# GpSimd scales the exponents of windowed attention, and ten heads take q and k whole

**Trace summary.** The page is one execution under the profiler, slowest core; times in us unless marked ns, Lnnn a source line. Parts: engine busy times, 40 slices in busy tenths (PEclk is TensorE's granted clock), DMA queues, the critical chain, the costliest instruction groups (busy, mean ns, idle before and its releaser), DMA issues.

```text
span 921.7 us, 14295 instructions
## 1 busy us (share of the span) xinstructions
PE 894.9 (97%) x5032; PEld 802.1 (87%) x5032; DVE 521.8 (57%) x1285; ACT 370.1 (40%) x998; POOL 178.4 (19%) x187
## 2 busy tenths in 40 slices
PE   6788999999999999999999999999999999999998
PEld 4667989889899898989989889899898898998996
DVE  5987787786543454743626827636368267264331
ACT  5666655555242233613506416224165153251320
POOL 4665733332031400000005220000033200000000
PEclk9878999999999999999999999999999999999999
DMA  6466545451131124132124342321242333303102
GB/s 189 154 196 214 163 133 186 128 180 51 57 109 58 53 82 140 46 115 92 58 82 136 92 152 78 115 92 45 82 137 90 115 128 94 113 1 114 58 30 74
DMA packets 58326, 97.46 MB, mean 106 GB/s; under 512 B 8816, under 2 KB 29456, under 8 KB 58256
## 3 DMA queue, kind: packets, MB, share of 16 engines
q1 hardware_dynamic: 54224, 80.03, 27.2%
q10 hardware_dynamic: 4032, 16.52, 5.7%
HBM read 72.85 MB, written 23.67 MB: 105 GB/s over the span
## 4 chain that ended last, share of the span: by engine, by line
PE 83%; DVE 5%; DMA 5%; POOL 3%; issue 2%; ACT 1%; SPq 1%; DVEq 0%; POOLq 0%
PE bank L1146 31%; PE bank L1128 19%; PE bank L1081 11%; PE bank L1090 11%; PE bank L1063 4%; PE bank L1031 3%; PE bank L1048 3%; DMA stage<-w 3%; POOL wc_lo L569 2%; DMA acc_dram<-acc 1%; PE bank L1071 1%; DVE probs L860 1%; DVE sums_eps L874 1%; ACT w_hi L600 0%; DVE acc L813 0%
## 5 line engine op out<-in xcount | busy, mean ns | idle before, releaser
L1128 PE MATMUL bank<-xc_hi,wc_hi 128*128 128x384 f32 x504 | 170.2, 338 | 2.6 <-ACT snap L633 2.4
L1128 PE MATMUL bank<-xc_hi,wc_lo 128*128 128x384 f32 x504 | 169.3, 336 | 0.0
L1146 PE MATMUL bank<-w_hi,hs_hi 128*128 128x512 f32 x432 | 168.3, 390 | 1.0 <-DVE hs_lo L805 1.0
L1128 PE MATMUL bank<-xc_lo,wc_hi 128*128 128x384 f32 x504 | 169.2, 336 | 0.0
L1146 PE MATMUL bank<-w_hi,hs_lo 128*128 128x512 f32 x432 | 168.4, 390 | 0.0
L1146 PE MATMUL bank<-w_lo,hs_hi 128*128 128x512 f32 x432 | 168.3, 390 | 0.0
L633 ACT ACTIVATE snap<-bank 128x384 f32<-128x384 f32 x108 | 52.9, 489 | 229.3 <-PE bank L1128 229.1
L813 DVE SCALAR_TENSOR_TENSOR acc<-bank,share,acc 128x512 f32<-128x512 f32 x54 | 40.4, 748 | 138.8 <-PE bank L1146 138.8
L569 POOL TENSOR_TENSOR wc_lo<-stage,wc_hi 128x256 fp32r<-128x256 f32 x36 | 28.2, 810 | 433.4 <-DVE w_sums L762 433.4
L1128 PEld LDWEIGHTS bank<-xc_hi,wc_hi 128*128 128x128 f32 x504 | 95.1, 189 | 6.0 <-ACT snap L633 3.9
L805 DVE SCALAR_TENSOR_TENSOR hs_lo<-snap,hs_hi 128x384 fp32r<-128x384 f32 x108 | 63.5, 588 | 60.4 <-ACT hs_hi L643 58.8
(11 more groups left out here) (87 smaller groups left out, 1485.2 us busy)
## 6 DMA issues: line engine op xcount, KB each, us to landing
stage<-w SPq DMA_DIRECT2D x128, 128.0 KB, 2.7
qk_raw<-qk ACTq DMA_DIRECT2D x28, 576.0 KB, 4.2
acc_dram<-acc SPq DMA_DIRECT2D x54, 256.0 KB, 2.0
acc<-acc_dram SPq DMA_DIRECT2D x54, 256.0 KB, 2.9
xs<-x_dram SPq DMA_DIRECT2D x16, 768.0 KB, 5.2
inv_bc<-inv_dram SPq DMA_DIRECT2D x32, 144.0 KB, 3.0
x_dram<-x SPq DMA_DIRECT2D x4, 1152.0 KB, 6.1
out<-acc SPq DMA_DIRECT2D x18, 256.0 KB, 2.0
```

Source lines behind the costliest of these rows:

```text
L1128: last = pe.matmul(ps[:, 0:GROUP], wt[:, w], xt[:, at], start=first and k == 0 and m == 0, stop=k == HALF_K - 1 and m == 2, skip_group_che ...
L1146: last = pe.matmul(y_later[t % 2][:, :], ht[:, h], wt[:, f * DM:(f + 1) * DM], start=at == 0 and m == 0, stop=at == FT - 1 and m == 2)
```

**Starting point.**

| | before |
|---|---|
| time, median of 3 runs (lowest to highest) | 920.53 us (919.77 to 922.25) |
| profiled execution, its time | 923.48 us |
| its span | 921.7 us |
| PE busy, share of the span | 894.9 us, 97% |
| DVE busy | 521.8 us, 57% |
| ACT busy | 370.1 us, 40% |
| POOL busy | 178.4 us, 19% |

**Reference program.**

```python
scores = scale * np.matmul(q, k.transpose(0, 1, 3, 2))    # 4 batches, 8 heads, 576 positions, 64 columns
mask = (rel >= 0) & (rel < 128)
scores = np.where(mask, scores + bias[None], -1000000000.0)
scores = scores - np.max(scores, axis=-1, keepdims=True)
attn = np.exp(scores)
attn = attn / (np.sum(attn, axis=-1, keepdims=True) + 1e-09)
attn_out = np.matmul(attn, v)
x = np.ascontiguousarray(attn_out.transpose(0, 2, 1, 3)).reshape(B * S, H * D)   # 2304 x 512
p = domain_probs / (domain_probs.sum(-1, keepdims=True) + 1e-09)
for e in range(4):
    h = np.maximum(x @ w1[e], 0.0)             # 512 x 1024
    out += p[:, e:e + 1] * (h @ w2[e])         # 1024 x 512
```

**Modification.** GpSimd multiplies each unit's exponents by the reciprocal of their sums, in place, before they are transposed; the turn, the copy and the way of the reciprocals through DRAM go, and VectorE copies the products with v without a factor. Ten heads instead of two take q and k whole, their units on alternate halves of TensorE's rows; q and k are loaded twice over the partitions for every head. The experts begin at step 10 of 34. The exponents have three buffers instead of two. TensorE runs eight products on zeros at the start, v comes padded in one transfer, and the reciprocals and outputs of a step stand at the end of VectorE's step.

```diff
-SLOTS = [(0, 1), (2, 3), (4,)]
+
+
+SLOTS = [(0, 2), (1, 3), (4,)]
+BANK_OF = {u: b for b, units in enumerate(SLOTS) for u in units}
...
-ALONE = HEADS + 3
-STEPS = NHEAD + 3
+ALONE = HEADS + 2
+STEPS = NHEAD + 2
...
-GROUP_STEPS += [[min(HEADS * r + 7 + k, STEPS - 2) for k in range(KT)] for r in range(1, BESIDE + 1)]
+GROUP_STEPS += [[min(HEADS * r + 6 + k, STEPS - 2) for k in range(KT)] for r in range(1, BESIDE + 1)]
...
-for _j, _n in enumerate([0, 1, 2, 1, 2, 1, 2, 1, 2, 2, 2, 4, 4, 4, 4]):
+for _j, _n in enumerate([0, 1, 2, 1, 2, 1, 2, 2, 2, 2, 4, 4, 4, 5]):
...
-RAW = 2
+RAW = ALONE
 QKBUFS = 3
-
-
-def attention_experts(nc, qk, va, vb, dp, w1, w2, out):
+PBUFS = 3
+
+IDLE = 8
...
-            rows = DH if n < RAW else P
-            eng.dma_start(qk_raw[n % QKBUFS][0:rows, :], qk[n:n + 1, 0:rows, :].rearrange("a d s -> (a d) s"))\
+            eng.dma_start(qk_raw[n % QKBUFS][:, :], qk[n:n + 1, :, :].rearrange("a d s -> (a d) s"))\
...
             for n in range(QKBUFS):
                 load_qk(sp, n)
-            sp.wait_ge(v_zeroed, VBUFS)
+            sp.dma_start(share[:, :], dp).then_inc(dp_in, 16)
             load_v(0)
+            load_v(1)
+            load_qk(sp, QKBUFS)
...
             def q_low(n):
 
                 need(pool, k_lo_done, n - RAW)
+                for u in range(UNITS):
+                    pool.wait_ge(scaled[u], n - 2)
...
+            def scale(n):
+
+                pool.wait_ge(rows_set, PBUFS)
+                for u in range(UNITS):
+                    pool.wait_ge(inv_done, n + 1)
+                    tile = probs[n % PBUFS][:, PCOL[u]:PCOL[u + 1]]
+                    pool.tensor_scalar(tile, tile, inv[n % 2][:, u:u + 1], None, ALU.mult).then_inc(scaled[u], 1)
...
                 for c in FIRST_CHUNKS.get(j, ()):
                     weights_lo(c)
+                if live(j):
+                    scale(j)
...
+                for u in chain(*SLOTS):
+                    act.wait_ge(scores_read[BANK_OF[u]], n + 1)
...
+            dve.memset(pt[:, 0:P], 0.0).then_inc(idle_set, 1)
...
-                need(dve, pt_ready[1], n - 1)
+                need(dve, pt_ready[1], n - PBUFS + 1)
...
-                need(dve, inv_turned, n)
-                dve.reciprocal(inv[:, :], sums_eps[:, :]).then_inc(inv_done, 1)
-
-            def keep_inv(n):
-                dve.wait_ge(inv_turned, n + 1)
-                if n >= 2:
-                    dve.wait_ge(inv_out[(n - 2) % INV_SLOTS], ((n - 2) // INV_SLOTS + 1) * 16)
-                if live(n + 2):
-                    dve.wait_ge(scores_ready[2], n + 3)
-                dve.tensor_copy(inv_t(n), o_bank[1][0:UNITS, INV_COL:INV_COL + P]).then_inc(inv_kept, 1)
+                need(dve, scaled[UNITS - 1], n - 1)
+                dve.reciprocal(inv[n % 2][:, :], sums_eps[:, :]).then_inc(inv_done, 1)
 
             def outputs(n):
 
                 b, h = divmod(n, HEADS)
-                half = n % 2
-                rows = slice(half * DH, (half + 1) * DH)
-                dve.wait_ge(inv_in[half], (n // 2 + 1) * 16)
-                dve.wait_ge(inv_turned, min(n + 2, NHEAD))
+                x_row = x_kt[n % 2 * DH:(n % 2 + 1) * DH, h // 2, b * SEQ:(b + 1) * SEQ]
+                dve.wait_ge(o_ready[0], n + 1)
+                for turn in range(2):
+                    dst, src = [a.rearrange("d (i t c) -> d i t c", t=2, c=P)[:, :, turn, :]
+                                for a in (x_row[:, 0:BANKC], o_bank[0][turn * DH:(turn + 1) * DH, :])]
+                    last = dve.tensor_copy(dst, src)
+                last.then_inc(x_done[0], 1)
+                dve.wait_ge(o_ready[1], n + 1)
                 if live(n + 3):
                     dve.wait_ge(scores_ready[2], n + 4)
-                x_row = x_kt[rows, h // 2, b * SEQ:(b + 1) * SEQ]
-                dve.wait_ge(o_ready[0], n + 1)
-                for turn in range(2):
-                    dst, src, by = [
-                        a.rearrange("d (i t c) -> d i t c", t=2, c=P)[:, :, turn, :]
-                        for a in (x_row[:, 0:BANKC], o_bank[0][turn * DH:(turn + 1) * DH, :], inv_bc[rows, 0:BANKC])]
-                    last = dve.tensor_tensor(dst, src, by, ALU.mult)
-                last.then_inc(x_done[0], 1)
-                dve.wait_ge(o_ready[1], n + 1)
-                dve.tensor_tensor(x_row[:, BANKC:SEQ], o_bank[1][0:DH, O_COL[1]:O_COL[1] + LASTQ],
-                                  inv_bc[rows, BANKC:SEQ], ALU.mult).then_inc(x_done[1], 1)
+                dve.tensor_copy(x_row[:, BANKC:SEQ], o_bank[1][0:DH, O_COL[1]:O_COL[1] + LASTQ])\
+                    .then_inc(x_done[1], 1)
...
-                if live(j - 2):
-                    keep_inv(j - 2)
                 if live(j + 2) and j + 2 >= RAW:
                     make_k_hi(j + 2)
                 hook(j - 1, 1, piece)
                 if live(j - 2):
                     transposed(j - 2)
-                if live(j - 3):
-                    outputs(j - 3)
-                if live(j - 1):
-                    reciprocals(j - 1)
                 hook(j - 1, 2, piece)
                 for r, k in group_tiles(j - 1):
                     group_lo(r, k)
-                if j == 2:
+                if j == 1:
                     make_shares()
                 if live(j + 1):
                     add_bias(j + 1, 0)
                     add_bias(j + 1, 1)
                 hook(j, 0, piece)
+                if live(j):
+                    reciprocals(j)
+                if live(j - 2):
+                    outputs(j - 2)
...
+            def whole_scores(n, banks):
+                raw = qk_raw[n % QKBUFS]
+                pe.wait_ge(qk_in[n % QKBUFS], (n // QKBUFS + 1) * 16)
+                for b in banks:
+                    need(pe, scores_read[b], n)
+                for u in sorted(chain(*(SLOTS[b] for b in banks))):
+                    b = BANK_OF[u]
+                    at, half = SLOTS[b].index(u) * SPAN, slice(b % 2 * DH, (b % 2 + 1) * DH)
+                    q0, k0, keys = u * P, max(u - 1, 0) * P, COL1[u] - COL0[u]
+                    last = pe.matmul(s_bank(n, b)[0:ROWS[u], at:at + keys], raw[half, q0:q0 + ROWS[u]],
+                                     raw[half, SEQ + k0:SEQ + k0 + keys], start=True, stop=True)
+                    if u == SLOTS[b][-1]:
+                        last.then_inc(scores_ready[b], 1)
...
+            def scores(n, banks):
+                if n < RAW:
+                    whole_scores(n, banks)
+                else:
+                    for b in banks:
+                        split_scores(n, b)
...
-                        pe.wait_ge(exp_done[u], n + 1)
+                        pe.wait_ge(scaled[u], n + 1)
...
-            def turn_inv(n):
-                pe.wait_ge(inv_done, n + 1)
-                pe.transpose(o_bank[1][0:UNITS, INV_COL:INV_COL + P], inv[:, :], ident[:, :]).then_inc(inv_turned, 1)
...
+            pe.wait_ge(idle_set, 1)
+            for i in range(IDLE):
+                pe.matmul(bank[5][:, 0:P], pt[:, 0:P], pt[:, 0:P], start=True, stop=True)
+            scores(0, (0, 1, 2))
...
             for j in range(STEPS):
                 if live(j + 1):
-                    scores(j + 1, 0)
-                    scores(j + 1, 1)
-                    if j + 1 <= S2_ALONE:
-                        scores(j + 1, 2)
+                    scores(j + 1, (0, 1, 2) if j + 1 <= S2_ALONE else (0, 1))
                 hook(j, 0, piece)
                 if live(j - 1):
                     transposes(j - 1)
                 if live(j - 2):
                     attend(j - 2, 0)
 
-                if live(j):
-                    pe.wait_ge(scores_read[2], j + 1)
-                need(pe, inv_kept, min(j - 1, NHEAD))
-                need(pe, x_done[1], j - 2)
-                if live(j - 2):
+                    if live(j):
+                        pe.wait_ge(scores_read[2], j + 1)
                     attend(j - 2, 1)
-                if live(j - 1):
-                    turn_inv(j - 1)
                 if live(j + 1) and j + 1 > S2_ALONE:
-                    scores(j + 1, 2)
+                    if live(j):
+                        pe.wait_ge(scores_read[2], j + 1)
+                    need(pe, x_done[1], j - 2)
+                    scores(j + 1, (2,))
```

**Outcome.** The kernel now needs 2.9% more time.

The kernel after the change took 945.68 us (median of 4 runs, 943.14 to 951.97), the kernel before 920.15 us on the same chips; the ratio is 1.029, with a 95% interval of 1.023 to 1.035. It is slower, and outside the range that was forecast.

A forecast was written before the change was run, and what follows sets the result against it. Up to 82.22 us attention runs without expert work, VectorE busy 9.72 of 10 us; from there TensorE is the limit. 6.8 + 5.5 + 1.2 − 1 − 1.5, about 11 us, hence 909; predicted 908 us, between 899 and 916.

The forecast's parts named there:

- the head that was moved there: Beside the experts TensorE carries one head more, about 3.2 us of scores, transpositions and products.
- the price of the scaling: GpSimd's scaling of 1,088 columns a head, put at between 1.7 and 3.1 us, most of it fitting a 7.5 us step.
- 1 to 2 us of waiting: Allowed around the first expert round, where four weight chunks and both subtractions of q and k share a step.
- counter-case: GpSimd's scaling takes 3 us or more, early steps grow, TensorE waits in the first expert round: 928 us; slower overall 0.10.
- Its other half: Part of the 928 us case: GpSimd's scaling slows VectorE beside it, so steps before the experts grow.
- The steps ahead of the experts: Before the experts, a step from one head's transpositions to the next takes (77.56 − 16.62) / 9 = 6.8 us.
- the step taken out: One step fewer in the stage before the experts, a gain of about 6.8 us.
- the forecast's 6.0 to 6.3 us: Length of a step before the experts after the change; nine such steps give another 4.5 to 7 us.
- The turn of the reciprocals: Beside the experts TensorE loses this turn, 0.20 us in each of 22 steps, 4.4 us of gain.
- this term: Beside the experts: 4.4 us gained without the turn, about 3.2 us lost to one more head, leaving 1.2 us of gain.
- the relief of VectorE: Before the experts VectorE, busy 9.72 of 10 us, loses the copy of k, 0.84 us a head in ten heads.
- The doubled first loads: At the start, whole heads double the first loads, which may cost 1 us.

**Why the prediction was wrong.**

The kernel took 945.68 us where 908 were forecast. The span of the profiled execution is 33.6 us above what the forecast gain of 11 us would have left of the span before: 21 us of that lie where attention and first expert share TensorE, 11 us ahead of it, 1.6 us behind it.

The main cause of the loss is GpSimd's time per head. Scaling 1,088 columns takes it 4.4 us a head; with the two subtractions for q and k (1.41 and 1.42 us) and the gaps between instructions that is 7.9 to 8.1 us in a step that TensorE does in 7.5, and 10.5 us where four weight chunks are split in the same step. From 79.42 to 123.62 us GpSimd's four steps with chunks take 44.2 us where TensorE needs 30; from there to 245.13 us its 15 steps take 121.5 us, 8.1 each, where TensorE needs 112.5. That is 14 and 9 us, and the stretch from the first expert product to the later experts grew by 21.3 us (271.4 to 292.7). On TensorE these 21.3 us are 10.2 us more of idle time and 11.1 us more of busy time. Some 3 of the 11.1 are the head that was moved there, as the kernel with one column scaled has them too (273.4 for 270.3 us). The other 8 go with a lower granted clock, 0.98 for 1.00: after five waits between 150 and 155.3 us the first expert's products of 384 columns took 0.52 us each, and 0.34 from 159.6 us on, with a mean clock of 0.83 between 150 and 160 us. So in this trace a late GpSimd costs TensorE the wait and, behind it, slower products.

With GpSimd scaling one column of each unit, every instruction and wait kept, the kernel took 923.95 us instead of 945.68, and that stretch 276.3 us. Part of this gain is clock: at the granted clock of the kernel after, 0.97, its executions took 931.01 us in the middle, against 945.30. With the same scaling written as a product of two tensors, 2.8 us a head, the kernel took 931.71 us at that clock and 278.6 us in the stretch.

Point by point:

- **The step that failed: the price of the scaling.** The forecast put a head at 1.7 to 3.1 us, from an affine selection (0.40 us for 256 columns) and a subtraction (0.73 us), as if a multiplication by one number per partition could not cost more than a two-tensor operation. It measured 0.985 us for 256 columns, 4.4 us a head. The row of another operation on the same engine was no bound.
- **The sum over GpSimd's step was not made.** Even at 3.1 us a head a step with four chunks is 3.1 + 2.8 + 3.0 = 8.9 us, over TensorE's 7.5, in four steps in a row. The forecast allowed 1 to 2 us of waiting there. A backlog is carried from step to step; it does not end with the step. The forecast's own counter-case, a scaling of 3 us or more that holds TensorE up at the first expert round, named this mechanism, at 928 us; it was right in kind and 18 us too low. Its other half, VectorE slowed beside the scaling, did not show in VectorE's largest group: its minima over 256 columns took 0.418 us between 125 and 245 us, 0.420 before.
- **The steps ahead of the experts were miscounted.** The forecast divided the time from 16.62 to 77.56 us by 9 steps, 6.8 us each. Those are eleven heads' transpositions, so ten steps of 6.1 us. The kernel after has ten heads there and nine steps of (75.69 − 14.11) / 9 = 6.8 us: the step taken out was given back by longer steps, and the first expert product, forecast some 11 us sooner, came at 81.7 instead of 82.0 us. In the last two steps GpSimd already needs 9.2 and 9.4 us for both subtractions, two chunks and the scaling. In the others TensorE waits five times, 8.0 us in all, for VectorE's minima, which now stand behind the outputs; with the outputs copied earlier the kernel took 940.74 us, 4.9 us less. With one column scaled and the outputs copied earlier, nine steps took 5.4 us each (14.25 to 63.29 us), below the forecast's 6.0 to 6.3 us.
- **TensorE's clock in these steps was no term of the forecast.** A step took 5.4 to 5.6 us where a head's nine transpositions took 1.24 us (one column scaled, before 24 us, and one column scaled with the outputs copied earlier, 33 to 49 us), some 7 us in the kernel after (1.72 to 2.16 us), and 8.5 us where they took 2.16 us throughout (scaling as a product of two tensors, 32 to 58 us). The last of these has the cheaper scaling and the longer step, so GpSimd's price alone does not set these early steps. What sets the clock there stays open, and so does the part of the ten whole heads: no kernel with the scaling moved and the old two whole heads was timed.
- **The turn of the reciprocals was worth 0.06 us a step, not 0.20.** A step beside the experts went from 105.47 − 97.91 = 7.56 us before to 151.64 − 144.14 = 7.50 us with one column scaled. The row of the turn was gone, but the two products that stand behind it grew from 0.18 to 0.32 us. In the timeline before, the product behind the turn starts 0.03 us after it (99.92 and 99.89 us), so most of the row's 0.20 us was not time that the step could get back. Over 22 steps that is 1.3 us instead of 4.4, and against it stands the head that was moved beside the experts, an estimated 3.2 us. So this term, forecast as 1.2 us of gain, was by that estimate a loss of about 2. Even with the scaling's columns gone the stretch is 4.9 us above the kernel before (276.3 us): TensorE is busy 3.1 us longer there and idle 1.8 us longer, of which one wait for the first outputs' operands is 1.7.
- **What was right:** the relief of VectorE, 33.63 of 60 us busy between 15 and 75 us where it had 51.43. That starting the experts a step sooner helps is not shown: with the start put back the kernel took 950.04 us, with intervals that overlap. The doubled first loads, put at 1 us of loss, did not show: the first transpositions began at 14.1 us instead of 16.4.

Without the scaling's columns and with the earlier outputs the kernel took 920.02 us, no faster than before in the median, so the 11 us that were forecast did not appear. How much of the rest is clock, in the early steps, and how much is waiting, the runs leave open: four executions of that kernel, at a granted clock of 0.986 to 0.989, took 911.93 to 914.53 us, six others at 0.974 to 0.981 took 919.00 to 924.56, and the kernel before on the same chip took 913.72 to 923.55 at 0.985 to 0.998.

**What to carry to other kernels.**

Before work is moved to an idle engine, add up that engine's step where it is fullest, with everything that already stands there, and compare it with the step of the engine that sets the pace; the mean share of 19% hid steps that were nearly full. Take the price from a row of the same operation, shape and operand kind, and where there is none treat it as open upward. And count the steps between two rows from the instructions, not from the pipeline's indices, before dividing by them.

**What the runs showed of the hardware.**

- On GpSimd a tensor_scalar (a product with one number per partition) was slower than a tensor_tensor product with that operand repeated along the row: 0.985 against 0.653 us for 256 columns. From 128 to 256 columns, early in the kernel, the first grew from 0.608 to 0.925 us, 2.5 ns a column, the second from 0.400 to 0.614 us, 1.7 ns a column. A head's five scalings in the first form took 4.04 to 4.11 us there, and 4.25 to 5.28 us between 125 and 245 us, so a price from a quiet stretch was too low for a full one; why they grew was not tested. The Trainium skill, "GPSIMD Engine Reference", section "Engine selection", says that work with one input runs there at roughly line rate and work with two at about half the rate of VectorE; for these two forms the trace shows the reverse order, and the measurement decides.
- One column of 128 partitions took 0.30 us on GpSimd, so five small instructions cost a head 1.4 us by themselves.
- TensorE's granted clock in the early steps differed from kernel to kernel. Between 15 and 75 us it was 0.83 before, 0.73 after, 0.84 with one column scaled, and 0.53 with the experts a step later, where TensorE's products took 49.75 of 60 us. Those are mixtures of the two levels, 1.2 and 2.4 GHz. The ten executions with one column scaled follow the clock: 917.85 to 920.01 us at a mean granted clock of 0.983 to 0.987 over the span, 927.89 to 933.82 us at 0.967 to 0.971.
